# The sinks' share of a windowed attention: from a product of its own to copies inside the pairs' squares

## The diff under test

The sink columns no longer get a square of their own. In each tile's own square the first 64 queries have zeros against the last 64 keys, and in the left square the last 64 queries have zeros against the first 64 keys. VectorE copies the 32 sink probabilities over those zeros, two copies for a pair (64 partitions, two heads by 32 columns), one step after the pair's exponentials, and TensorE waits for them before it transposes the pair. The value products on these halves take their values from a side tile, in which the sinks' values stand in the rows that the zeros had; it is loaded for each tile (8 loads of 128 partitions by 1,056 elements, in place of 2 of 528). The gather, the sinks' transpose, its copy and the sinks' product go, for the 16 groups that had them.

```diff
-            if _m % 2 and _m // 4 % NT >= 2:
-                TURNS.append(("sink", _m // 2))
...
+SIDED = [t for t in range(TILES) if t % NT >= 2]
+sided_n = {t: n for n, t in enumerate(SIDED)}
+placed_n = {m: n for n, m in enumerate(m for m in range(N_PAIR) if m // 4 in sided_n)}
...
+            def load_side_values(t):
+                n = sided_n[t]
+                if n >= 2:
+                    sp.wait_ge(valued, 4 * SIDED[n - 2] + 4)
+                sp.dma_start(v_side[n % 2][:, :, :], vS_in[n].rearrange("p (s c) -> p s c", c=H * DV)).then_inc(s_side[n % 2], 16)
...
+                    if g % 2 and t in sided_n:
+                        load_side_values(t)
...
-            def sinks_gather(g):
-                n, first = sink_n[g], 4 * g % N_PROB
-                act.wait_ge(exped, 4 * g + 4)
...
-            def sinks_out(g):
-                n = sink_n[g]
-                act.wait_ge(turned, turn_index[("sink", g)] + 1)
...
+            def place_sinks(m):
+                i, first = m // 4 % NT, 2 * m % N_PROB
+                own, left = (0, P + SINKS) if i % 2 == 0 else (P + SINKS, 0)
+                pair = slice(first, first + 2)
+                dve.wait_ge(exped, 2 * m + 2)
+                dve.tensor_copy(probs[0:D, pair, own + D:own + D + SINKS], probs[0:D, pair, P:P + SINKS]).then_inc(placed, 1)
+                dve.tensor_copy(probs[D:P, pair, left:left + SINKS], probs[D:P, pair, P:P + SINKS]).then_inc(placed, 1)
...
                 if n < N_HEAD:
                     mask_scores(n)
+                if n % 2 == 0 and n // 2 - 1 in placed_n:
+                    place_sinks(n // 2 - 1)
...
+                    if m in placed_n and head % 2 == 0:
+                        pe.wait_ge(placed, 2 * placed_n[m] + 2)
...
-            def turn_sinks(g):
-                n = turn_index[("sink", g)]
-                wait_turn_bank(n)
-                pe.wait_ge(gathered, sink_n[g] + 1)
-                pe.transpose(tr_bank[n % 2][:, 0:P], p_cat[:, :], ident[:, :]).then_inc(turned, 1)
...
-                if sinks_first and m % 2 == 0:
...
-                    pe.matmul(bank[:, 0:GV], p_ts[:, sink_n[g] % 2, :], vs_sl[:, GV * (g % 2):GV * (g % 2) + GV],
-                              start=True, stop=False, skip_group_check=True)
...
+                            sided = n is not None and block != half
+                            v = v_side[n % 2][:, 1 - block, cols] if sided else v_sl[:, slot, cols]
+                            ins = pe.matmul(bank[rows, DV * place:DV * place + DV], p_t[:, m % N_PT, own], v,
+                                            start=m % 2 == 0 and at_ == 0, stop=False, skip_group_check=True)
```

More of the change, by code:

```diff
@@ L131 @@
 turn_index = {u: n for n, u in enumerate(TURNS)}
-SINK_GROUPS = [g for kind, g in TURNS if kind == "sink"]
-sink_n = {g: n for n, g in enumerate(SINK_GROUPS)}
+SIDED = [t for t in range(TILES) if t % NT >= 2]
+sided_n = {t: n for n, t in enumerate(SIDED)}
+placed_n = {m: n for n, m in enumerate(m for m in range(N_PAIR) if m // 4 in sided_n)}
 MASK_FIRST, MASK_SECOND, MASK_EVEN, MASK_ODD = 0, P, P + BAND, P + 2 * BAND
@@ L230, in build @@
         v_sl = at("v_sl", A_V, [3, H * DV])
-        vs_sl = at("vs_sl", A_VS, [2 * GV])
+        v_side = [at(f"v_side{i}", E_S + 2 * H * DV * i, [2, H * DV]) for i in range(2)]
         masked = at("masked", A_MASKED, [N_MASKED, BAND])
@@ L234, in build @@
         p_t = at("p_t", A_PT, [N_PT, 512])
-        p_ts = at("p_ts", A_PTS, [2, P])
-        p_cat = at("p_cat", A_CAT, [P])
         x_nat = at("x_nat", A_X, [2, DM])
@@ L316, in build @@
         s_first_k, s_first_q = sem("first_keys_loaded"), sem("first_queries_loaded")
-        s_ks, s_vs = sem("sink_keys_loaded"), sem("sink_values_loaded")
+        s_ks, s_side = sem("sink_keys_loaded"), [sem(f"side_values_loaded{i}") for i in range(2)]
         s_v = [sem(f"v_loaded{i}") for i in range(3)]
@@ L323, in build @@
         scored, masked_ready, exped = sem("scored"), sem("masked_ready"), sem("exped")
-        gathered = sem("sink_columns_gathered")
+        placed = sem("sinks_placed")
         turned = sem("turned")
-        pt_act, pt_dve, pt_sink = sem("pt_by_scalar"), sem("pt_by_vector"), sem("pt_sinks")
+        pt_act, pt_dve = sem("pt_by_scalar"), sem("pt_by_vector")
         valued, sums_done, rsum_done, x_nat_ready = sem("valued"), sem("sums_done"), sem("rsum_done"), sem("x_natural_ready")
@@ L506, in attention_loads @@
                         load_sink_keys(1)
-                        load_sink_values(1)
+                    if g % 2 and t in sided_n:
+                        load_side_values(t)
                     if is_general and g % 2 and g < 2 * TILES + 3:
@@ L523, in _ @@
             stage_in(2)
-            load_sink_values(0)
             def general_loads(g):
@@ L769, in exps @@
                     group = before // 4
-                    act.wait_ge(turned, turn_index[("sink", group) if ("sink", group) in turn_index
-                                                   else ("pair", 2 * group + 1)] + 1)
+                    act.wait_ge(turned, turn_index[("pair", 2 * group + 1)] + 1)
                 act.activation(probs[:, n % N_PROB, 0:w], masked[:, n % N_MASKED, 0:w], ACT.Exp,
                                bias=least[:, n % 8:n % 8 + 1], scale=-1.0).then_inc(exped, 1)
-            def sinks_gather(g):
-                n, first = sink_n[g], 4 * g % N_PROB
-                act.wait_ge(exped, 4 * g + 4)
[L778 to L781, removed]
             def pair_out(m):
@@ L789, in pair_out @@
                    .then_inc(pt_act, 1)
-            def sinks_out(g):
-                n = sink_n[g]
-                act.wait_ge(turned, turn_index[("sink", g)] + 1)
-                if n >= 2:
-                    act.wait_ge(valued, 2 * SINK_GROUPS[n - 2] + 2)
-                act.activation(p_ts[:, n % 2, :], tr_bank[turn_index[("sink", g)] % 2][:, 0:P], ACT.Copy).then_inc(pt_sink, 1)
             def x_high(t):
@@ L849, in _ @@
                     mask_by_act((MASK_ODD, prev_keep, P), (MASK_ODD + P, sink_keep, SINKS), (MASK_ODD + P + SINKS, diag_keep, P))
-                if n % 4 == 3 and n // 4 in sink_n:
-                    sinks_gather(n // 4)
                 for m in range(0, N_PAIR, 2):
@@ L854, in _ @@
                         pair_out(m)
-                for g in SINK_GROUPS:
-                    if turn_step(2 * g + 1) == n:
-                        sinks_out(g)
                 for t in range(TILES):
@@ L1244, in wait_turn_bank @@
                     pe.wait_ge(pt_dve, m // 2 + 1)
-                if kind == "sink":
-                    pe.wait_ge(pt_sink, sink_n[m] + 1)
                 if kind == "x":
@@ L1286, in values @@
                     pe.wait_ge(pt_dve, m // 2 + 1)
-                sinks_first = ("sink", g) in turn_index
-                if sinks_first and m % 2 == 0:
-                    if g % 2 == 0 and t % NT == 2:
-                        pe.wait_ge(s_vs, 16 * (t // NT + 1))
-                    pe.wait_ge(pt_sink, sink_n[g] + 1)
-                    pe.matmul(bank[:, 0:GV], p_ts[:, sink_n[g] % 2, :], vs_sl[:, GV * (g % 2):GV * (g % 2) + GV],
-                              start=True, stop=False, skip_group_check=True)
+                n = sided_n.get(t)
+                if n is not None and m % 4 == 0:
+                    pe.wait_ge(s_side[n % 2], 16 * (n // 2 + 1))
                 at_ = 0
@@ L1296, in values @@
                     h, place = head % H, head % 4
-                    for _, slot in blocks(t):
+                    cols = slice(DV * h, DV * h + DV)
+                    for block, (_, slot) in enumerate(blocks(t)):
                         for half in (0, 1):
                             rows, own = slice(64 * half, 64 * half + 64), slice(at_ + 64 * half, at_ + 64 * half + 64)
-                            ins = pe.matmul(bank[rows, DV * place:DV * place + DV], p_t[:, m % N_PT, own],
-                                            v_sl[:, slot, DV * h:DV * h + DV], start=not sinks_first and m % 2 == 0 and at_ == 0, stop=False,
-                                            skip_group_check=True)
+                            sided = n is not None and block != half
+                            v = v_side[n % 2][:, 1 - block, cols] if sided else v_sl[:, slot, cols]
+                            ins = pe.matmul(bank[rows, DV * place:DV * place + DV], p_t[:, m % N_PT, own], v,
+                                            start=m % 2 == 0 and at_ == 0, stop=False, skip_group_check=True)
                         at_ += P
@@ L1380, in _ @@
                         turn_pair(m)
-                        if ("sink", m // 2) in turn_index and m % 2:
-                            turn_sinks(m // 2)
                 for _ in range(count // 2):
@@ L1561 @@
     sink_k = k[:, :, 0:SINKS, :].transpose(0, 3, 1, 2).reshape(B, D, H * SINKS)
-    sink_v = np.zeros((B, 4, SINKS, 2, 4, DV), np.float32)
-    for h in range(H):
```

(9 more changed lines are left out.)

## What the kernel has to compute

```python
scores = scale * np.matmul(q, k.transpose(0, 1, 3, 2))
keep = (pos[None, :] < n_sink) | ((rel >= 0) & (rel < window))
a = softmax(np.where(keep, scores, -1e9))
x = np.matmul(a, v)                         # n_sink = 4, window = 128
h = np.maximum(x @ w_in, 0); u, v = h[..., :512], h[..., 512:]
gated = u * (einsum('ts,bsd->btd', w_spatial, normalised(v)) + b_spatial)
x = gated @ w_out
u = x + (np.maximum(x.T @ w_tok1, 0) @ w_tok2).T
return u + np.maximum(u @ w_ch1, 0) @ w_ch2
```

## The kernel as it stood

| | before |
|---|---|
| median of 3 runs | 489.25 us |
| the profiled execution: its own time, its span | 489.97 us, 488.1 us |
| TensorE busy (PE) | 476.9 us, 98% of the span |
| VectorE busy (DVE) | 275.4 us, 56% |
| ScalarE busy (ACT) | 208.5 us, 43% |
| GpSimd busy (POOL) | 227.8 us, 47% |
| chain that ended last | PE 94%, DVE 3%, ACT 1% |
| granted TensorE clock, mean | 0.999 of 2.4 GHz |

### Profiler output for the unedited kernel

The page is one execution under the profiler, slowest core; times in us unless marked ns, Lnnn a source line. Parts: engine busy times, 40 slices in busy tenths (PEclk is TensorE's granted clock), DMA queues, the critical chain, the costliest instruction groups (busy, mean ns, idle before and its releaser), DMA issues.

```text
span 488.1 us, 8877 instructions
## 1 busy us (share of the span) xinstructions
PE 476.9 (98%) x3310; PEld 424.9 (87%) x3310; DVE 275.4 (56%) x650; ACT 208.5 (43%) x443; POOL 227.8 (47%) x244
## 2 busy tenths in 40 slices
PE   5999999999999999999999999999999999999997
PEld 4777889889888899998888998898898998999895
DVE  6778875886675327653221366556843559443324
ACT  5898876776673431113331343123422224242210
POOL 4554552643262679305886549975313222242200
PEclk9999999999999999999999999999999999999999
DMA  5764323432301333102675224343132111221002
GB/s 184 264 196 152 109 89 119 123 126 83 109 3 50 97 123 110 50 0 60 214 240 172 66 69 126 112 131 105 43 130 85 46 44 43 104 72 64 1 0 86
DMA packets 28364, 48.81 MB, mean 100 GB/s; under 512 B 3104, under 2 KB 9248, under 8 KB 28320
## 3 DMA queue, kind: packets, MB, share of 16 engines
q1 hardware_dynamic: 28176, 48.23, 31.0%
q10 hardware_dynamic: 144, 0.00, 0.0%
HBM read 41.93 MB, written 6.29 MB: 99 GB/s over the span
## 4 chain that ended last, share of the span: by engine, by line
PE 94%; DVE 3%; ACT 1%; issue 1%; DMA 1%; DVEq 0%; ACTq 0%
PE bank L1218 26%; PE bank L1219 25%; PE bank L1220 25%; PE bank L1300 5%; PE bank L1257 4%; PE bank L1233 3%; PE bank L1234 2%; PE bank L1292 1%; PE bank L1273 1%; PE bank L1506 1%; DVE masked L969 1%; DMA par_i<-params 1%; DVE q_st L953 0%; PE bank L1265 0%; DVE q_st L958 0%
## 5 line engine op out<-in xcount | busy, mean ns | idle before, releaser
L647 POOL TENSOR_TENSOR sw_lo<-stage,sw_hi 128x512 fp32r<-128x512 f32 x32 | 44.0, 1398 | 108.4 <-ACT sw_hi L735 108.4
L772 ACT ACTIVATE probs<-masked,small 128x288 f32<-128x288 f32 (+1 forms) x96 | 49.0, 512 | 32.2 <-DVE small L969 30.2
L609 POOL TENSOR_TENSOR k_lo<-k_raw,k_hi 128x512 fp32r<-128x512 f32 x23 | 29.7, 1292 | 60.2 <-ACT k_hi L701 60.2
L1218 PE MATMUL bank<-hch_hi,wc_hi 128*128 128x512 f32 x144 | 56.4, 392 | 0.0
L1219 PE MATMUL bank<-hch_lo,wc_hi 128*128 128x512 f32 x144 | 56.4, 392 | 0.0
L1220 PE MATMUL bank<-hch_hi,wc_lo 128*128 128x512 f32 x144 | 56.0, 389 | 0.0
L969 DVE CUSTOM_DVE_ANT_0 masked<-bank,masks 128x288 f32<-128x288 f32 (+1 forms) x96 | 40.7, 426 | 22.5 <-PE bank L1234 20.0
L1233 PE MATMUL bank<-k_hi,q_st 128*128 128x288 f32 (+1 forms) x96 | 34.7, 363 | 4.3 <-DVE q_st L953 3.6
L1143 DVE TENSOR_TENSOR st<-bank,st 128x512 f32<-128x512 f32 x16 | 11.1, 692 | 49.4 <-PE bank L1220 49.4
L751 ACT ACTIVATE hch_hi<-bank 128x256 fp32r<-128x256 f32 x16 | 6.1, 384 | 64.6 <-PE bank L1220 64.6
L628 POOL TENSOR_TENSOR wc_lo<-stage,wc_hi 128x512 fp32r<-128x512 f32 x24 | 32.2, 1343 | 2.0
(11 more groups left out here) (176 smaller groups left out, 1404.0 us busy)
## 6 DMA issues: line engine op xcount, KB each, us to landing
stage<-w_c SPq DMA_DIRECT2D x36, 256.0 KB, 2.9
stage<-parked SPq DMA_DIRECT2D x32, 256.0 KB, 2.6
k_raw<-kT SPq DMA_DIRECT2D x23, 256.0 KB, 2.8
q_raw<-qT SPq DMA_DIRECT2D x23, 256.0 KB, 3.2
v_sl<-vL SPq DMA_DIRECT2D x12, 264.0 KB, 3.1
parked<-sw_raw SPq DMA_DIRECT2D x6, 512.0 KB, 4.0
outT<-out_sb SPq DMA_DIRECT2D x11, 256.0 KB, 2.2
stage<-w_sp SPq DMA_DIRECT2D x12, 192.0 KB, 2.5
```

The lines of the kernel that those rows point to most:

```text
L609: pool.tensor_tensor(k_lo[:, hs, c0:c0 + P], raw, k_hi[:, hs, c0:c0 + P], ALU.subtract).then_inc(k_ready, 1)
L647: pool.tensor_tensor(lo, staged(n), hi, ALU.subtract).then_inc(w_lo_ready, 1)
L772: act.activation(probs[:, n % N_PROB, 0:w], masked[:, n % N_MASKED, 0:w], ACT.Exp, bias=least[:, n % 8:n % 8 + 1], scale=-1.0).then_inc(ex ...
L1218: pe.matmul(out, a_hi, b_hi, start=first, stop=False, skip_group_check=skip)
```

## Measured

About level: a run takes 0.21% more time than it did.

The changed kernel takes 490.5 us (median of 20 runs, 490.08 to 491.64) beside 489.51 us before (20 runs): a ratio of 1.0021, with a 95% interval of 1.0015 to 1.0028. It is slower by 0.2%; 483.8 us were forecast. The profiled execution took 490.14 us, its span is 488.3 us.

What follows compares the result with a forecast made beforehand. TensorE was taken to set the attention stage's pace: 9.0 us leave its path, 3.5 us go to waits for VectorE's late masking, 5.5 us stay won, giving 483.8 us, range 479.8 to 489.8 us.

Steps and rivals of the forecast that it cites:

- The gain, put at 9.0 us: Attention stage, TensorE's path: sinks' product (0.45 us) and one transpose (0.11 us) go in each of 16 groups, 9.0 us in all.
- The copies' length, put at 0.2 us each, 13 us in all: VectorE in the attention stage: four added copies a group at 0.2 us each, 0.8 us a group, 13 us over the stage.
- The loads of a group, put at 5.1 us for VectorE and 5.4 us for TensorE after the change: Per attention group of four heads: VectorE rises from about 4.3 to 5.1 us, TensorE falls to 5.4 us and still leads.
- I put a bit under 40% of the 9.0 us down to such waits: Attention stage: TensorE waits for the next scores' masking, late on a nearly full VectorE; 3.5 us lost, 5.5 us kept.
- The way to the slower side, copies at 0.4 us because they wait for the exponentials, 492 us: Attention groups: copies wait in VectorE's order, VectorE needs some 6.2 us a group, time near 492 us; slower had chance 0.17.
- The side tiles' 4.3 MB, put as hidden: Attention's side tile loads: 4.3 MB, asked for half a tile or more ahead, should be hidden.

## Looking back

### Why the prediction was wrong

**The main cause.** The change took a product and a transpose from TensorE in 16 groups of four heads and gave VectorE 64 copies. Both are real and nearly equal: with the copies (and TensorE's wait for them) left out the kernel takes 479.96 us, so the removal is worth 9.7 us, and the copies cost 490.5 - 479.96 = 10.5 us. From 45 to 75 us VectorE was busy for 23.77 of 30 us before and is busy for 28.96 after; a step there now waits for VectorE's masking, copies and low halves, where it waited for TensorE's products.

**The gain, put at 9.0 us: right.** It was summed from 0.56 us a group on TensorE's path. Without the copies 9.7 us were won (ratio 0.9805, 0.9787 to 0.9824), and the interval holds 9.0. TensorE's busy time fell from 476.9 to 468.0 us, by 8.9.

**The copies' length, put at 0.2 us each, 13 us in all: right for a copy alone, too low in place.** Undisturbed they take 0.18 and 0.19 us. Together they took 16.2 us, because nine that met a GpSimd instruction lasted 0.51 to 0.95 us. And the copies pushed the queries' low half (a subtraction by VectorE, untouched by the diff) behind GpSimd's split of the normalised inputs: five of these took 1.76 to 1.78 us, not 0.69; over the stage the low halves took 4.4 us more than before. That is 20.6 us of durations where 13 were counted. They overlap with their neighbours a little, so in busy time a group grew by 0.9 us, from 4.6 to 5.5, where 0.8 were counted. Issuing GpSimd's split earlier brought 2.5 us to the changed kernel (487.96 us) and nothing to the kernel before (489.73 us).

**The loads of a group, put at 5.1 us for VectorE and 5.4 us for TensorE after the change: a little low, and averages.** VectorE's was 18.06 of 25 us times a group of 6 us, 4.3 us, plus 0.8 us for the copies; the stretch begins in a tile without outside sinks. Over the 16 groups that count VectorE was busy for 73.33 us before and is for 88.37 us after, 4.6 and 5.5 us a group. TensorE's own load is best read with the copies left out, where it hardly waits: 92.71 us, 5.8 us a group. By these averages TensorE still leads, as was forecast. But the groups take 101.06 us with the copies and 92.83 us without them, and nearly all of the difference lies in half of them: the third to seventh of the first batch's eight, and the first, third and fifth of the second's (in the changed kernel 43.02 to 75.51, 104.78 to 112.33, 118.88 to 126.43 and 132.14 to 139.68 us; a group is counted from one start of its normalisation to the next). In these VectorE is busy for 96 to 97% of the time after the change, in the others for 91% at most. These eight together (us, then busy by engine), in the kernel before, in the changed kernel and without the copies:

```profile
sum 52.26, PE 51.66 PEld 44.98 DVE 41.92 ACT 40.85 POOL 28.69; mean PE 12.92 PEld 11.25 DVE 10.48 ACT 10.21 POOL 7.17
...
sum 55.13, PE 51.28 PEld 42.72 DVE 53.16 ACT 36.07 POOL 27.15; mean PE 12.82 PEld 10.68 DVE 13.29 ACT 9.02 POOL 6.79
...
sum 47.21, PE 47.21 PEld 42.67 DVE 41.50 ACT 36.76 POOL 29.24; mean PE 11.80 PEld 10.67 DVE 10.38 ACT 9.19 POOL 7.31
```

Here VectorE has 53.16 us, 6.6 us a group, against 47.21 us for TensorE, 5.9 us a group, and the eight take 7.9 us longer than without the copies. The other eight take 45.93 us with the copies and 45.62 us without: there they cost next to nothing. The rest of the 10.5 us lies outside the 16 groups.

**The step that failed: "I put a bit under 40% of the 9.0 us down to such waits".** It put 3.5 us down to late masks, and held that TensorE still leads, from a comparison of average loads. In half of the groups VectorE leads (6.6 us against 5.9), and the loss was over 100%: 10.5 us. Of it 8.0 us come from occupying VectorE (copies of the same size written aside, read by nobody, gave 487.98 us) and 2.5 us from TensorE's wait for the copies.

**The way to the slower side, copies at 0.4 us because they wait for the exponentials, 492 us: close in time, wrong in cause.** The first copies show 0.0 us of idle time before them; they never waited for an exponential. What lengthened them was GpSimd.

**The side tiles' 4.3 MB, put as hidden: nothing shows against it.** Their loads were there too with the copies left out, in the fastest kernel of all.

A small part lies behind the attention. In the profiled executions the changed kernel's last group is ready 1.9 us earlier than before, its first product with the spatial weights 0.5 us, and its end comes 0.2 us later: the attention keeps 1.9 us of the gain, 1.4 are lost up to that product and 0.7 behind it. Ahead of the product ScalarE waits for a spatial weights' load, with an eviction behind it that TensorE waits for (1.1 us). With the copies left out this is there too (15.9 us from the last group to that product, 16.4 us changed, 15.0 us before). What it costs was not tested.

Left open: how the 8.0 us divide between the copies' own time and their collisions with GpSimd; the order of GpSimd's program took away 2.5 us, but not all collisions.

### What to carry to other kernels

Moving work from the bounding engine to one that is busy four fifths of the time in that very stage can move the bound: write the loads of both engines period by period, from a stretch that holds only the periods in question, and take the larger in each. An average over the periods hides it: over all 16 groups TensorE's load stays the larger (5.8 against 5.5 us), in eight of them VectorE's is (6.6 against 5.9 us). Look also at what the new instructions push: here an instruction that the diff does not touch slid behind a long one of GpSimd and took 1.07 us longer, more than the two copies (0.37 us) that had pushed it. And leave the work out once (no copies: 479.96 us), so that gain and price are known apart.

### What the runs showed of the hardware

In the pairs named here an operation of VectorE from SBUF to SBUF and one half of GpSimd's split of the normalised inputs (vn_hi, then vn_lo, 128x512 each) stood behind one another, whichever began later: a copy of 64x64 lasted 0.65 us and not 0.18 behind vn_hi, a 64x512 operation 1.76 us and not 0.69 behind vn_lo, and GpSimd's vn_hi 1.15 us and not 0.62 behind that operation. All nine lengthened copies of the changed kernel ended 0.04 to 0.05 us behind the end of a GpSimd instruction. Not every pair does so: 0.55 us of a GpSimd operation on one element a partition left two copies beside it at 0.20 and 0.19 us. The profile counts this standing as busy time, so a busy VectorE is partly a waiting one. VectorE's masking, which reads a PSUM bank, was not lengthened in the one place looked at: 0.46 us from 103.58 us on in the changed kernel with GpSimd's split issued earlier, with vn_lo running from 103.41 to 104.71 us.
